# Splitting VectorE's solve between two slots, with a new order of the Gram product, the state's turn and the loads

**Profile.** How to read it: one execution, slowest core, us unless ns; L and a number is a source line. 1 busy time by engine, 2 the same in 40 slices (tenths; PEclk the granted TensorE clock), 3 DMA queues, 4 the chain that set the end, 5 groups by cost and what they waited for, 6 DMA issues and landing times.

```text
span 1216.6 us, 38407 instructions
## 1 busy us (share of the span) xinstructions
PE 1072.6 (88%) x16838; PEld 915.9 (75%) x16838; DVE 574.4 (47%) x864; ACT 407.0 (33%) x551; POOL 325.8 (27%) x278
## 2 busy tenths in 40 slices
PE   3488877988898899989999999999499999988997
PEld 2277866877888888867888888888278888866885
DVE  8555447456555654252777677767631111101110
ACT  1144433433443344414333333332033333322331
POOL 7343355145314531001222222221112222221221
PEclk7679988988798889999999999999699999988999
DMA  4353434343334322170142333330303133333000
GB/s 117 72 124 89 102 73 118 83 104 78 88 109 100 86 74 74 47 239 19 53 138 70 116 119 115 116 114 17 90 22 119 39 123 114 113 119 107 22 12 1
DMA packets 140870, 107.44 MB, mean 88 GB/s; under 512 B 89320, under 2 KB 118000, under 8 KB 140580
## 3 DMA queue, kind: packets, MB, share of 16 engines
q1 hardware_dynamic: 130560, 84.99, 25.4%
q0 software_dynamic: 6016, 16.05, 4.3%
q10 hardware_dynamic: 4132, 3.96, 1.0%
HBM read 87.51 MB, written 22.09 MB: 90 GB/s over the span
## 4 chain that ended last, share of the span: by engine, by line
PE 70%; DVE 12%; POOL 5%; issue 4%; ACT 3%; DMA 3%; SPq 2%; ACTq 0%; POOLq 0%; DVEq 0%
PE pair L1220 21%; PE pair L1201 19%; PE pair L1208 6%; DVE products L1290 4%; PE pair L1015 3%; POOL AG L590 3%; DVE T_rows L1295 3%; PE pair L1188 2%; PE bank L1083 2%; PE pair L1102 2%; POOL abk_own L597 2%; PE pair L936 2%; PE bank L1108 2%; PE pair L953 2%; PE pair L883 1%
## 5 line engine op out<-in xcount | busy, mean ns | idle before, releaser
L1220 PE MATMUL pair<-abk_own,H_nat 128*128 x992 | 277.9, 433 | 2.0 <-DVE S_nat L1497 1.7
L1201 PEld LDWEIGHTS pair<-H_nat,rvm 128*128 128x128 f32 x1984 | 235.5, 196 | 24.6 <-issue 13.1
L1201 PE MATMUL pair<-H_nat,rvm 128*128 128x128 f32 x1984 | 237.2, 279 | 13.5 <-issue 11.1
L1220 PEld LDWEIGHTS pair<-abk_own,H_nat 128*128 128x128 f32 x992 | 183.8, 190 | 72.1 <-issue 3.3
L691 ACT ACTIVATE rvm<-ring_own 128x2560 f32 x62 | 145.0, 2339 | 102.2 <-issue 79.5
L842 ACT ACTIVATE H_nat<-pair 128x512 f32<-128x512 f32 x62 | 37.0, 597 | 321.7 <-PE pair L1208 321.7
L1497 DVE TENSOR_SCALAR S_nat<-pair,gate_all 128x320 f32<-128x320 f32 x62 | 34.1, 551 | 206.4 <-PE pair L1220 203.7
L1490 DVE TENSOR_SCALAR H_nat<-pair 128x512 f32<-128x512 f32 x62 | 42.5, 686 | 165.9 <-PE pair L1208 150.7
L672 POOL DMA_INDIRECT out<-S_nat,token_all x31 | 31.5, 1016 | 245.3 <-DVE S_nat L1497 237.3
L672 POOL DMA_INDIRECT between<-S_nat,token_all x31 | 33.9, 1094 | 233.9 <-DVE S_nat L1508 225.8
L590 POOL TENSOR_TENSOR AG<-abk_own,F_run 40x512 f32<-40x512 f32 x48 | 56.6, 1178 | 147.2 <-DVE T_nat L1298 138.7
(11 more groups left out here) (140 smaller groups left out, 1485.7 us busy)
## 6 DMA issues: line engine op xcount, KB each, us to landing
abk_own<-w SPq DMA_DIRECT2D x16, 1280.0 KB
ring_own<-w SPq DMA_DIRECT2D x16, 512.0 KB
ring_own<-w SPq DMA_DIRECT2D x32, 256.0 KB
t_dram<-T_rows SPq DMA_DIRECT2D x12, 384.0 KB, 3.2
ring_own<-w SPq DMA_DIRECT2D x32, 128.0 KB
w_in<-wT SPq DMA_DIRECT2D x48, 80.0 KB
abk_own<-aT SPq DMA_DIRECT2D x24, 160.0 KB
abk_own<-bT SPq DMA_DIRECT2D x24, 160.0 KB
```

The costliest lines, as they stand in the source:

```text
L1201: mm(to, w1_now[:, par, k * F + m * P:k * F + m * P + P], xT[:, (0, 2 - m // 4)[k], :], start=(m % 4 == 0 and k == 0), stop=False, skip_gr ...
L1220: last = mm(bank[5][:, 0:DM], hidT[par][:, k, :], ring2[:, bass.ds(place, 1), k, :].rearrange("p a d -> p (a d)"), start=(k == 0), stop=(k ...
```

**Starting point.**

- time, median of 3 runs: 1225.48 us (1224.92 to 1229.19)
- the profiled execution, its own time: 1218.4 us
- its span in the profile: 1216.6 us, mean granted clock of TensorE 0.926
- TensorE matmuls, whole span: 1072.6 us busy (88%)
- VectorE, ScalarE, GpSimd, whole span: 574.4 us (47%), 407.0 us (33%), 325.8 us (27%)
- a slot, from one set's `solved` to the next (384.16 to 425.10 us): 40.9 us
- that slot's neighbour, 344 to 385 us: TensorE 36.7 us busy, VectorE 23.9, ScalarE 16.2, GpSimd 16.6, granted clock 0.88
- transfers, whole span: 140870 packets, 107.44 MB; 89320 packets under 512 B

**Reference program.**

```python
def _attn_ref(r, k, v, w, a, b):
    B, H, S, D = r.shape                      # 4, 8, 768, 40
    state = np.zeros((B, H, D, D), dtype=np.float32)
    y = np.zeros_like(r)
    for t in range(S):
        kt, vt, rt = (k[:, :, t], v[:, :, t], r[:, :, t])
        wt, at, bt = (w[:, :, t], a[:, :, t], b[:, :, t])
        y[:, :, t] = np.einsum('bhd,bhde->bhe', rt, state)
        Sa = np.einsum('bhde,bhe->bhd', state, at)
        state_decay = state * wt[:, :, None, :] - np.einsum('bhd,bhe->bhde', Sa, bt)
        state = state_decay + np.einsum('bhd,bhe->bhde', vt, kt)
    return y

# then x = _moe_ref(y), result = _moe2_ref(x): 8 experts, 320 -> 1024 -> 320 with a
# relu, the expert of a token by the argmax of its logits
```

**Change tried.** VectorE's solve is cut at row 8: rows 1 to 7 of set j + 2 are done at the end of slot j, behind `lg_sum` and ahead of `turn_first`; rows 8 to 15 follow in the next slot where the whole solve stood. GpSimd scales the first chunk's a at the end of the slot ahead, and b and k together, chunk by chunk, under one semaphore. TensorE does `state_natural` ahead of `grams_b`, and ScalarE its copies in the same order. SyncE sends G ahead of the load of r, and fetches it ahead of the loads of v and a. b and k lie beside each other for each chunk, as do U and v, so `inner` takes U and v in one matmul; b, k and v are loaded by four transfers each (rows of 64 elements) in place of two (rows of 128), and the copy of U is two instructions of ScalarE instead of one. `state_natural` and its copy leave out the partitions from 104 on. The buffer of U and v has a memset of its own. The diff, without the changes that only follow from the new layouts and the one semaphore:

```diff
 NBLK = C // BLK
+SPLIT = BLK // 2
 SOLVE_STEPS = 2 * (BLK - 1) + 1
 T_DMAS = 2 * NBLK
 RUN = 2 * NPAIR * CC
+BK_COLS = 2 * NPAIR * CC * 2 * C
 WAYS = ((0, 0), (0, 1), (1, 0), (1, 1))
...
         a_in = abk_in[:, 4]
-        b_in = [abk_in[:, n] for n in (0, 2)]
-        k_in = [abk_in[:, n] for n in (1, 3)]
+        bk_in = [abk_own[:, at:at + BK_COLS].rearrange("p (b a c r t) -> p b a c r t", b=2, a=NPAIR, c=CC, r=2)
+                 for at in (0, BK_COLS)]
         rvm = sb("rvm", [P, 5, 2, NPAIR, P])
-        r_in = [rvm[:, n] for n in (0, 2)]
-        vT_in = [rvm[:, n] for n in (1, 3)]
+        r_in = [rvm[:, n] for n in (0, 1)]
         M = rvm[:, 4].rearrange("p b a t -> p (b a t)").rearrange(
...
         Z_diag = part(ring1_own, 0, 3, 2 * NPAIR, P)
+        UV_even = ring1_own[:, 3 * 2 * NPAIR * P:]
+        UV_odd = rvm[:, 2:4].rearrange("p n b a t -> p (n b a t)")
+        UV_in = [t.rearrange("p (b a c r t) -> p b a c r t", b=2, a=NPAIR, c=CC, r=2) for t in (UV_even, UV_odd)]
         ring2 = part(abk_own, 0, 2, FC, DM)
...
 
+            def load_chunks(dst, src, k, role, signal):
+                t, s = set_of(k)
+                for o in range(2):
+                    for b in range(2):
+                        sp.dma_start(dst[head_rows(o), b, :, :, role ^ o, :].rearrange("d a c t -> d (a c) t"),
+                                     src[(2 * s + b) * NT + t, o].rearrange("d a (c t) -> d (a c) t", t=C)
+                                     ).then_inc(signal, 16)
+
             def load_bk(k):
-                load_two(b_in[k % 2], bT, k, bk_landed[k % 2])
-                load_two(k_in[k % 2], kT, k, bk_landed[k % 2])
+                load_chunks(bk_in[k % 2], bT, k, 0, bk_landed[k % 2])
+                load_chunks(bk_in[k % 2], kT, k, 1, bk_landed[k % 2])
 
...
                              w2[s, e].rearrange("(k p) d -> p k d", p=P)).then_inc(w_landed, 16)
+
+            def send_gram(k):
+                sp.wait_ge(gb_copied, k + 1)
+                if k >= 2:
+                    sp.wait_ge(g_landed, 16 * k)
+                    sp.wait_ge(solve_step, SOLVE_STEPS * (k - 1))
+                send_g(k)
+
+            def fetch_gram(k):
+                sp.wait_ge(g_sent[k % 2], 16 * 2 * NBLK * (k // 2 + 1))
+                fetch_g(k)
 
...
                     fetch_d(solve_set)
+                if grams and j >= 0:
+                    send_gram(gram_set)
+                if solves:
                     if solve_set >= 2:
                         sp.wait_ge(y_ready, 2 * solve_set - 2)
                     load_two(r_in[solve_set % 2], rT, solve_set, rv_landed[solve_set % 2])
-                    load_two(vT_in[solve_set % 2], vT, solve_set, rv_landed[solve_set % 2])
+                if grams and j >= 0:
+                    fetch_gram(gram_set)
+                if solves:
+                    load_chunks(UV_in[solve_set % 2], vT, solve_set, 1, rv_landed[solve_set % 2])
                 if loads:
                     sp.wait_ge(a_scaled, 4 * load_set)
                     load_two(a_in, aT, load_set, a_landed)
                     if load_set < 2:
                         load_bk(load_set)
-                if grams:
-                    sp.wait_ge(gb_copied, gram_set + 1)
-                    if gram_set >= 2:
-                        sp.wait_ge(g_landed, 16 * gram_set)
-                        sp.wait_ge(solve_step, SOLVE_STEPS * (gram_set - 1))
-                    send_g(gram_set)
-                    sp.wait_ge(g_sent[gram_set % 2], 16 * 2 * NBLK * (gram_set // 2 + 1))
-                    fetch_g(gram_set)
+                if grams and j < 0:
+                    send_gram(gram_set)
+                    fetch_gram(gram_set)
                 if load_set >= 2 and loads:
...
 
-            def scale_run(k, t, signal):
-                runs = t.rearrange("p b a (c t) -> p (b a c) t", t=C)
+            def scale_first(k):
+                pool.wait_ge(f_scanned, k + 1)
+                pool.wait_ge(a_landed, 32 * (k + 1))
+                if k >= 3:
+                    pool.wait_ge(r_ready, 2 * k - 4)
+                scale_a(2 * k)
+
+            def scale_bk(u):
+                k, c = divmod(u, CC)
+                both = bk_in[k % 2].rearrange("p b a c r t -> p (b a) c r t")[:, :, c]
+                ends = E_run[:, k % 2, 2:].rearrange("p (n t) -> p n t", t=C + 1)[:, c::CC, 0:C]
                 nc.gpsimd.tensor_tensor(
-                    runs, runs, E_run[:, k % 2, 2:].rearrange("p (n t) -> p n t", t=C + 1)[:, :, 0:C], ALU.mult
-                    ).then_inc(signal, 1)
-                pool.wait_ge(signal, k + 1)
+                    both, both, ends.unsqueeze(2).to_broadcast([P, 2 * NPAIR, 2, C]), ALU.mult).then_inc(bk_scaled, 1)
+                pool.wait_ge(bk_scaled, u + 1)
 
...
                 if grams:
-                    pool.wait_ge(f_scanned, gram_set + 1)
-                    pool.wait_ge(a_landed, 32 * (gram_set + 1))
+                    if gram_set == 0:
+                        scale_first(0)
                     if nats and nat_set:
                         pool.wait_ge(solve_step, SOLVE_STEPS * (nat_set + 1))
+                    if gram_set >= 2:
+                        pool.wait_ge(r_ready, 2 * gram_set - 3)
+                    scale_a(2 * gram_set + 1)
+                    pool.wait_ge(bk_landed[gram_set % 2], 128 * (gram_set // 2 + 1))
                     for u in (2 * gram_set, 2 * gram_set + 1):
-                        if u >= 5:
-                            pool.wait_ge(r_ready, u - 4)
-                        scale_a(u)
-                    pool.wait_ge(bk_landed[gram_set % 2], 64 * (gram_set // 2 + 1))
-                    scale_run(gram_set, b_in[gram_set % 2], b_scaled)
-                if grams:
-                    scale_run(gram_set, k_in[gram_set % 2], k_scaled)
+                        scale_bk(u)
                 if nats:
                     mask_gk(2 * nat_set)
                 if grams:
                     cut_g(gram_set)
                 if nats:
                     mask_gk(2 * nat_set + 1)
+                if grams and gram_set + 1 < NK:
+                    scale_first(gram_set + 1)
 
...
             def ut_out(u):
+                k, c = divmod(u, CC)
                 act.wait_ge(ut_ready, u + 1)
-                copy(U_T[:, :, :, :].rearrange("p h a t -> p h (a t)"),
-                     pair[0][:, :, NPAIR * D:NPAIR * (D + C)], ut_copied)
+                for o in range(2):
+                    q = half_rows(o)
+                    copy(UV_in[k % 2][q, ::1 - 2 * o, :, c, o, :],
+                         pair[0][q, :, NPAIR * D:NPAIR * (D + C)].rearrange("p h (a t) -> p h a t", t=C), ut_copied)
 
...
                         gk_out(u + 2)
+                    if chain:
+                        s_out(u)
                     if c == 1 and grams:
                         gb_out(j + 2)
-                    if chain:
-                        s_out(u)
                     if c == 0 and chain:
...
                     for a in range(NPAIR):
-                        last = mm(pair[0][:, b, a * P:a * P + SPAN], Z_diag[:, diag_of(u), b * NPAIR + a, :],
-                                  ident[:, 0:SPAN], start=True, stop=True)
+                        last = mm(pair[0][0:SPAN, b, a * P:a * P + SPAN],
+                                  Z_diag[:, diag_of(u), b * NPAIR + a, 0:SPAN], ident[:, 0:SPAN], start=True, stop=True)
                 last.then_inc(sn_ready, 1)
...
                 k, c = divmod(u, CC)
-                pe.wait_ge(ut_copied, u + 1)
-                pe.wait_ge(rv_landed[k % 2], 64 * (k // 2 + 1))
+                pe.wait_ge(ut_copied, 2 * (u + 1))
+                pe.wait_ge(rv_landed[k % 2], 96 * (k // 2 + 1))
                 pe.wait_ge(nat_copied, min(u + CC + 1, NU))
...
                             q = half_rows(o)
-                            mm(pair[2][half_rows(o), o, at:at + C], U_T[q, b ^ o, a, :], r_in[k % 2][q, b, a, rt],
-                               start=True, stop=True)
-                        for o in range(2):
-                            q = half_rows(o)
-                            last = mm(pair[2][half_rows(1 - o), o, at:at + C], vT_in[k % 2][q, b, a, rt],
+                            last = mm(pair[2][:, o, at:at + C], UV_in[k % 2][q, b, a, c].rearrange("p r t -> p (r t)"),
                                       r_in[k % 2][q, b, a, rt], start=True, stop=True)
...
                         grams_k(u + CC)
+                    if chain:
+                        state_natural(u)
                     if c == 1 and grams:
                         grams_b(j + 2)
                     if j == -2 and c == 1:
                         pe.wait_ge(cleared, CLEARS)
-                    if chain:
-                        state_natural(u)
                     if c == 0 and chain:
...
 
-            def solve(k):
+            def solve_first(k):
                 if k == 0:
                     dve.wait_ge(rows_set, 2)
```

(52 more changed lines are left out.)

**Predicted.** The prediction took a ring over VectorE's solve, GpSimd's scaling and TensorE's Gram product of b as the bound. Ten slots giving 30 us, the slot behind 3 us, less 1 us for the start: 1225.5 - 32 = 1193 us, range 1174 to 1214.

**After the run.** New time over old: 0.9671, so faster.

The kernel after takes 1188.22 us, the median of four runs (1182.67 to 1190.92), against 1227.34 us for the kernel before, the median of its four: ratio 0.9671, 95% interval 0.9623 to 0.9718. That is 39 us less; 32 us less were forecast, and 1193 us with a range of 1174 to 1214. Each ratio in this document is taken from the fast runs alone, so it can differ a little from the ratio of the two medians.

What follows compares the result with a forecast made beforehand.

Steps and rivals of the forecast that it cites:

- The bound: Recurrence slot of 40.9 us: VectorE's solve, GpSimd's scaling, TensorE's Gram product of b, back to VectorE; TensorE waited 26.6 us.
- GpSimd would be ready only 1 to 3 us sooner: GpSimd's scaling in each slot: two of four scalings of a leave, but b and k must both end before the Gram product.
- the 2.96 us of the rows that moved: VectorE's solve in each slot: seven of fifteen rows leave the path through GpSimd and TensorE, 357.24 - 354.28 us.
- TensorE then bounds the slot at 38.2 us, 3 us each in ten slots: Recurrence slots: TensorE's work sets their length, read from a slot without the scaled-b wait; about 30 us saved in all.
- the joined products of v and U save half a microsecond: TensorE's `inner` in each slot: one matmul taking v and U together saves perhaps half a microsecond more.
- the state's turn fills what is left of the wait: TensorE in each slot: the turn, placed ahead of the Gram product, occupies the remaining wait for GpSimd's scaled b.
- The fetch of G: SyncE's queue: issued ahead of other loads, about 3 us before VectorE wants it, it should come in time in shorter slots.
- The strongest way to a slower kernel: SyncE's load queue: shorter rows, twice the issues; b and k, or G, 4 us late in ten slots gives about 1236 us.
- The slot behind the full ones: The slot after the ten, whose chain runs from the solve over the transfers to the join: another 3 us saved.
- the start: The stretch ahead of the slots: it gets longer, for which 1 us is taken off the gain.

**Why the prediction was right, and where single steps missed.**

The main cause is the split of the solve, VectorE's serial piece of fifteen rows, into two parts in two slots. Put alone into the kernel before, it took the time from 1225.6 to 1191.0 us (ratio 0.968, interval 0.954 to 0.982), which within the spread is the gain of the whole change (1188.2 us, ratio 0.967). Taken alone out of the kernel after, it cost 1207.8 - 1188.2 = 19.6 us. The second number is smaller, and the other parts without the split were worth 16.6 us by themselves: the gains do not add. Which of them gave that was not tried one by one.

- The bound. I said that a ring over VectorE's solve, GpSimd's scaling and TensorE's Gram product of b sets the slot, and that TensorE's wait for GpSimd shows it. Right: that wait was 26.6 us over eight slots, 4.9 us after the change, 4.4 us with the split alone, and 20.1 us with the split taken back.
- The forecast that GpSimd would be ready only 1 to 3 us sooner, as b and k must now both be scaled ahead of the Gram product. The new order on GpSimd was nearly neutral: from the start of its scaling to the scaled b it took 7.2 us before (363.25 to 370.50 us) and 7.0 us after (372.19 to 379.16 us), as two scalings of a have left the ring. So nearly all of the 2.96 us of the rows that moved reached the ring.
- The term "TensorE then bounds the slot at 38.2 us, 3 us each in ten slots". The mechanism held, the size did not. There are nine full slots, and they fell to 36.7 us on average, 4.5 us less each. I took the 38.2 us from a slot that ran at 0.91 of the clock itself. With the clock full a slot of the kernel after takes 34.8 to 37.5 us; the longest two still hold waits, one of them 3.3 us for GpSimd. The clock in the nine slots went from 0.88 to 0.98 as the waits went, and TensorE's busy time fell by 18.7 us. A step for the clock was missing; I counted it for the state's turn alone, which takes 3.67 us at a granted clock of 0.50 and 1.96 us at 1.00. The Trainium skill, page TensorE: Matmul & The Clock Gate, section HAM oscillation, describes idle stretches that return a kernel to the lower level again and again; the trace agrees in kind, as the turn behind a wait for GpSimd of 2.5 us (ended at 411.4 us) ran at 0.50 and the one without a wait at 1.00.
- The term "the joined products of v and U save half a microsecond". Wrong in sign. The joined product takes 2.0 us for 32 matmuls where the two products of before took 1.1 us for 64, both at full clock:

```profile
496.86 2.00 PE L1101 MATMUL pair<-rvm 64*128 64x64 f32 x32 [1.37 <-ACT lg_parts L722]
498.80 1.40 PE L1114 MATMUL bank<-rvm,S_nat 128*104 128x64 f32 x13
```

```profile
527.24 0.28 PE L1066 MATMUL pair<-rvm,U_T 64*64 64x64 f32 x2 [0.63 <-ACT lg_parts L691]
...
528.33 1.68 PE L1083 MATMUL bank<-rvm,S_nat 128*104 128x64 f32 x16
```

  In the first fence (after) the next product begins at 498.80, 1.9 us behind the first matmul; in the second (before) at 528.33, 1.1 us behind it. The Trainium skill, page TensorEngine Tiling (Array Packing), section Tiling Modes, lists four independent tiles for 64x64 and two for 64x128. An estimate from that: half the matmuls over half the tiles take the same time. The measurement decides, and it shows 0.9 us more. A slot has two such products, 1.8 us. The narrower turn of the state, which the prediction did not count, gives back 2 x 0.32 = 0.6 us of it at full clock (1.96 to 1.64 us). Still the kernel with the old layout, the old products and the old turn, and everything else of the change, took 1188.1 us, the same as with the new ones. Its idle time of TensorE for which the profile names no cause was 15.0 us over nine slots, against 5.1 us; what causes these idle times stays open, as they were 4.6 us in the kernel before with as many matmuls, and 10.2 us with the Gram product of b ahead of the turn and as few matmuls as in the kernel after.
- The term "the state's turn fills what is left of the wait". True as a description, worth nothing once the split is in: with the Gram product of b ahead of the state's turn again the kernel took 1188.3 us. With the wait down to 4.9 us there was little left to fill.
- The fetch of G, which "should come in time". It came late: VectorE waited 0.8 to 3.0 us for it in seven of the nine full slots. That cost TensorE little, 2.1 us in all at the product that needs VectorE's turned T. The order of the transfers matters in the kernel as it is: with G sent and fetched behind the loads again the time was 1212.0 us, 24 us more. But the order repairs what the new layout spoils. With the long-row loads of before, the split alone reached 1191.0 us with G behind them.
- The strongest way to a slower kernel was the load queue, with shorter rows and more issues. It was the right danger: the queue carries 7.4 us more in a slot, and 24 us would have been lost without the new order of G.
- The slot behind the full ones, forecast 3 us shorter, got 4.0 us longer (32.1 to 36.1 us), and the start cost 3.6 us instead of 1 us. With the split alone that slot took 33.4 us, and with the old layout beside the other parts 32.6 us, so most of the loss goes with the layout. What follows took 5.6 us more, which was not forecast. In the two profiled executions the sum is 40.5 - 4.0 - 3.6 - 5.6, about 27 us, where the forecast was 30 + 3 - 1 = 32 us and the medians differ by 39 us. That the forecast came so close is in part luck: a gain in the full slots that was a quarter too small stood against losses that were mostly left out.

**What to carry to other kernels.**

When a serial piece on a side engine sets a ring, look for idle time of that engine in the slot ahead and move a part of the piece there; the gain is the idle time of the bounding engine and what its clock gives back, and the second can be nearly as large as the first (18.7 and 21.9 us here). A change that carries parts of several kinds deserves each part run alone: here one part alone gave as much as the whole, one repaired what another had spoiled, one did nothing beside the rest, and the gains did not add. Compare the stretches outside of the changed ones too: what the other parts gave in the full slots was lost around them. A queue that the chain of waits names can be level with the real bound; take time out of it before you believe it.

**What the runs showed of the hardware.**

- The time that a transfer holds SyncE's queue goes with the number of its rows more than with its bytes. A load of b or k took about 0.35 us as 80 rows of 512 elements (160 KB), 0.34 us as 80 rows of 1024 elements (320 KB, b and k side by side in memory), and 0.8 us as 320 rows of 64 elements (80 KB). The packets of the whole kernel went from 140870 to 181906 at the same 107.4 MB.
- Matmuls of 64x128 weights followed each other at 62 ns (2.0 us for 32), those of 64x64 weights at 17 ns (1.1 us for 64), with the same 64 elements streamed. One that replaces two of the small ones would have had to take 34 ns to break even.
- Sixteen f32 matmuls that stream 104 columns took 1.64 us with 128x104 weights and 1.96 us with 128x128 weights, both at full clock.
- TensorE did the same 1048 to 1050 matmuls of a slot in 32.1 to 32.7 us of busy time at a granted clock of 1.00 (kernel with the old layout), in 34.7 to 36.7 us at 0.87 to 0.88 and in 38.0 us at 0.82 (kernel before). The orders of some of them differ between the two kernels.
